# Sums of exponentials inverted per lane, and a new order of the opening, in a fused attention and MLP kernel

## The edit

One addition and one reciprocal per step over both lanes (128x2) become one of each per lane (128x1), with waits that count lanes. In the order by lags the first lane's operations stand 0.3 of a step before the second's. The lists `FIRST_PLACES` of all engines are replaced; they now name places for about 21 steps where they named them for about 27 to 29, and behind them the order by lags holds.

```diff
 # FIRST_PLACES["vector"]
-        "DEN": (28, 42, 57, 74, 95, 109, 119, 138, 151, 175, 194, 217, 239, 259, 283, 302, 316,
-            339, 360, 384, 400, 428, 443, 471, 489,),
-        "RDEN": (30, 43, 59, 76, 97, 112, 122, 140, 152, 176, 195, 218, 240, 260, 284, 306, 322,
-            341, 366, 385, 401, 434, 451, 472, 491,),
+        "DEN": (22, 35, 50, 51, 63, 64, 82, 83, 105, 108, 114, 115, 129, 137, 148, 157, 168, 173,
+            192, 193, 206, 222, 241, 247, 260, 268, 288, 295, 299, 307, 332, 334, 346, 358, 364,
+            372, 397, 408, 421, 423, 443, 446, 465, 472, 477, 488,),
+        "RDEN": (27, 37, 53, 55, 67, 68, 87, 89, 107, 110, 117, 118, 143, 145, 151, 159, 170, 174,
+            196, 198, 219, 224, 248, 249, 269, 270, 294, 296, 309, 319, 338, 345, 350, 361, 376,
+            378, 412, 419, 431, 432, 445, 449, 469, 485, 490, 493,),
...
@@ dve_order
-        out += [(lag(kind, s), (kind, s)) for kind in ("DEN", "RDEN")]
+        for lane in range(2):
+            out += [(lag(kind, s) + 0.3 * (lane - 1), (kind, 2 * s + lane)) for kind in ("DEN", "RDEN")]
@@ gpsimd, NORM
-                    pool.wait_ge(rden_ready, t // 2 + 1)
+                    pool.wait_ge(rden_ready, t + 1)
@@ scalar, EXP
                     if t >= 4:
-                        act.wait_ge(den_ready, t // 2 - 1)
+                        act.wait_ge(den_ready, t - 3)
@@ vector
                 elif kind == "DEN":
-                    s = op[1]
-                    dve.wait_ge(probs_ready, 2 * s + 2)
-                    if s:
-                        dve.wait_ge(rden_ready, s)
-                    nc.vector.tensor_scalar(den_eps[:, :, :], den[:, 2 * (s % 2):2 * (s % 2) + 2, :], EPS, None,
+                    t = op[1]
+                    dve.wait_ge(probs_ready, t + 1)
+                    if t >= 2:
+                        dve.wait_ge(rden_ready, t - 1)
+                    nc.vector.tensor_scalar(den_eps[:, t % 2, :], den[:, t % 4, :], EPS, None,
                                             ALU.add).then_inc(den_ready, 1)
                 elif kind == "RDEN":
-                    s = op[1]
-                    dve.wait_ge(den_ready, s + 1)
-                    if s >= 2:
-                        dve.wait_ge(normed, 2 * s - 2)
-                    nc.vector.reciprocal(rden[:, 2 * (s % 2):2 * (s % 2) + 2, :], den_eps[:, :, :]).then_inc(rden_ready, 1)
+                    t = op[1]
+                    dve.wait_ge(den_ready, t + 1)
+                    if t >= 4:
+                        dve.wait_ge(normed, t - 3)
+                    nc.vector.reciprocal(rden[:, t % 4, :], den_eps[:, t % 2, :]).then_inc(rden_ready, 1)
```

More of the change, by code:

```diff
@@ L227 @@
     "tensor": {
[20 rows of a table removed]
[17 rows of a table added]
     },
     "vector": {
-        "TOP": (0, 1, 3, 5, 7, 8, 10, 2, 4, 6, 9, 12, 14, 16, 11, 13, 15, 18, 20, 22, 24, 17, 19,
[20 rows of a table removed]
-        "DEN": (28, 42, 57, 74, 95, 109, 119, 138, 151, 175, 194, 217, 239, 259, 283, 302, 316,
-            339, 360, 384, 400, 428, 443, 471, 489,),
-        "RDEN": (30, 43, 59, 76, 97, 112, 122, 140, 152, 176, 195, 218, 240, 260, 284, 306, 322,
[7 rows of a table removed]
+        "TOP": (0, 1, 4, 6, 8, 10, 12, 2, 3, 5, 7, 9, 11, 14, 13, 16, 18, 20, 23, 25, 28, 15, 17,
[18 rows of a table added]
+        "DEN": (22, 35, 50, 51, 63, 64, 82, 83, 105, 108, 114, 115, 129, 137, 148, 157, 168, 173,
+            192, 193, 206, 222, 241, 247, 260, 268, 288, 295, 299, 307, 332, 334, 346, 358, 364,
+            372, 397, 408, 421, 423, 443, 446, 465, 472, 477, 488,),
@@ L281 @@
+        "RDEN": (27, 37, 53, 55, 67, 68, 87, 89, 107, 110, 117, 118, 143, 145, 151, 159, 170, 174,
[8 rows of a table added]
     },
     "scalar": {
[8 rows of a table removed]
-        "MASK": (12, 15, 25, 26, 35, 45, 49, 60, 64, 70, 81, 87, 93, 97, 107, 111, 120, 125, 138,
[3 rows of a table removed]
-        "EXP": (19, 20, 32, 33, 46, 47, 55, 63, 76, 79, 86, 94, 95, 100, 117, 118, 123, 131, 150,
[18 rows of a table removed]
[9 rows of a table added]
+        "MASK": (14, 15, 25, 26, 36, 39, 52, 61, 67, 74, 76, 83, 91, 97, 107, 112, 119, 125, 135,
+            144, 156, 172, 176, 190, 200, 207, 221, 227, 238, 246, 266, 270, 280, 288, 297, 302,
+            316, 329, 340, 343, 358, 365, 379, 383, 394, 404,),
@@ L314 @@
+        "EXP": (17, 18, 28, 29, 42, 44, 60, 62, 80, 81, 85, 87, 99, 101, 111, 115, 129, 134, 152,
[18 rows of a table added]
     },
     "gpsimd": {
[6 rows of a table removed]
-        "SHIFT": (11, 12, 18, 19, 25, 28, 33, 38, 46, 49, 53, 54, 59, 65, 69, 72, 78, 83, 90, 97,
-            102, 109, 115, 127, 130, 143, 153, 157, 164, 165, 179, 181, 190, 192, 200, 202, 210,
-            217, 223, 224, 235, 236, 247, 251, 258, 262, 271, 272, 279, 285, 291, 292, 297, 301,
-            308, 312, 319,),
-        "NORM": (16, 17, 24, 26, 31, 32, 43, 44, 55, 56, 63, 64, 67, 70, 80, 81, 87, 88, 105, 106,
[12 rows of a table removed]
+        "KR": (0, 2, 7, 10, 21, 30, 41, 42, 170, 177, 189, 196, 208, 220, 229, 249,),
@@ new lines @@
+        "QR": (1, 3, 4, 6, 16, 32, 40, 50, 51, 68, 72, 77, 90, 97, 128, 137, 169, 178, 179, 197,
+            207, 219, 227, 235, 258, 266,),
+        "WS": (5, 11, 12, 13, 23, 27, 24, 38, 34, 39, 35, 43, 56, 52, 64, 65, 74, 69, 75, 93, 95,
+            113, 107, 124, 118, 132, 130, 140, 144, 157, 145, 158,),
+        "SHIFT": (8, 9, 15, 17, 22, 26, 31, 37, 47, 49, 53, 54, 60, 63, 70, 71, 78, 85, 92, 94,
+            102, 112, 114, 119, 129, 138, 150, 151, 155, 161, 173, 181, 182, 187, 192, 202, 212,
+            213, 217, 221, 230, 234, 241, 244, 253, 255, 264,),
@@ L339 @@
+        "NORM": (14, 18, 25, 28, 33, 36, 44, 45, 55, 57, 58, 59, 73, 76, 79, 83, 88, 89, 104, 105,
[11 rows of a table added]
     },
     "sync": {
[7 rows of a table removed]
-        "RAW": (8, 20, 13, 22, 21, 26, 33, 32, 35, 45, 48, 51, 56, 59, 64, 60, 76, 73, 82, 74, 98,
[4 rows of a table removed]
-        "WSK": (28, 34, 31, 36, 37, 49, 44, 53, 57, 68, 77, 71, 78, 84, 83, 86, 96, 100, 105, 125,
[3 rows of a table removed]
-        "WIN": (88, -1, 119, -1, 122, -1, 134, -1, 139, -1, 157, -1, 158, 199, 201, 203, 214, 217,
-            218, 225, 234, 235, 236, 237, 249, 250, 252, 253, 259, 277, 279, 280, 282, 297, 299,
-            305, 308, 309, 315, 319, 321, 323, 324, 329,),
@@ L360 @@
-        "WOUT": (102, -1, 127, -1, 132, -1, 146, -1, 149, -1, 161, -1, 166, 168, 177, 180, 182,
-            187, 188, 197, 204, 205, 206, 219, 220, 221, 227, 231, 241, 246, 247, 251, 255, 257,
-            260, 261, 269, 270, 271, 272, 281, 285, 287, 288, 293, 294, 296, 300, 302, 303, 310,
-            316, 317, 318, 322, 325, 326, 327,),
-        "VS": (152, 172, 173, 181, 192, 195, 208, 209, 210, 228, 254, 258, 264, 290, 304, 306,),
-        "OUT": (223, 262,),
[9 rows of a table added]
+        "RAW": (13, 18, 16, 19, 23, 36, 30, 37, 44, 46, 45, 55, 52, 59, 64, 69, 76, 74, 82, 90, 99,
+            93, 103, 117, 119, 137, 133, 144, 146, 152, 147, 162,),
@@ L366 @@
+        "WSK": (22, 34, 29, 38, 47, 48, 60, 56, 62, 57, 78, 66, 85, 80, 87, 94, 100, 115, 113, 116,
[3 rows of a table added]
+        "WIN": (91, -1, 112, -1, 123, -1, 138, -1, 149, -1, 158, -1, 160, 176, 197, 198, 207, 220,
+            225, 226, 227, 233, 240, 247, 248, 252, 255, 256, 257, 273, 275, 279, 281,),
+        "WOUT": (122, -1, 135, -1, 143, -1, 145, -1, 154, -1, 159, -1, 170, 175, 177, 182, 189,
[3 rows of a table added]
+        "OUT": (253, 280,),
     },
```

## The computation

```python
def _attn_ref(q, k, v):                      # (4, 8, 576, 64)
    scores = scale * np.matmul(q, k.transpose(0, 1, 3, 2))
    kth = np.partition(scores, -32, axis=-1)[..., -32:-31]
    scores = np.where(scores >= kth, scores, -1000000000.0)
    scores = scores - np.max(scores, axis=-1, keepdims=True)
    attn = np.exp(scores)
    attn = attn / (np.sum(attn, axis=-1, keepdims=True) + 1e-09)
    return np.matmul(attn, v)
# x: (2304, 512), heads side by side
h = x @ w_in                                 # (512, 2048)
x = (h * (1.0 / (1.0 + np.exp(-h)))) @ w_out # (2048, 512)
a = x @ w1; b = x @ w2                       # (512, 1024) each
out = (a * b @ w3) @ w_out2
```

## Where the time went without the edit

| | |
|---|---|
| time, median of 3 runs | 1086.92 us (1085.43 to 1087.32) |
| the profiled execution | 1086.83 us, span 1085.0 us |
| TensorE (PE) busy | 1053.7 us, 97% |
| VectorE (DVE) busy | 927.1 us, 85% |
| ScalarE (ACT) busy | 770.6 us, 71% |
| GpSimd (POOL) busy | 627.7 us, 58% |
| granted TensorE clock | 0.998 of full |
| chain that ended last | PE 63%, DVE 23%, ACT 5%, issue 5%, POOL 3% |

### One profiled run, no edit

One profiled execution on the slowest core, in us unless ns is written; L12 is line 12 of the kernel. 1 busy time (PEld: TensorE's weight loads), 2 busy tenths in 40 slices (PEclk: granted clock), 3 DMA queues, 4 the chain that ended last, 5 costly groups with the idle time before them and its releaser, 6 DMA issues.

```text
span 1085.0 us, 24154 instructions
## 1 busy us (share of the span) xinstructions
PE 1053.7 (97%) x7880; PEld 980.5 (90%) x7880; DVE 927.1 (85%) x2035; ACT 770.6 (71%) x1896; POOL 627.7 (58%) x803
## 2 busy tenths in 40 slices
PE   7999889999999999999999999999999999999998
PEld 4555779999999999999999999999999999999997
DVE  6999999899998999999999999999999999981111
ACT  4888889777777777777767777777677777764221
POOL 4877999766545555666545566665554545543211
PEclk9999999999999999999999999999999999999999
DMA  8999997989973997699859976998589648963962
GB/s 312 339 301 364 334 330 274 314 325 369 350 258 133 378 328 259 219 356 385 286 163 334 335 273 209 345 384 301 173 305 333 249 149 304 324 220 122 358 221 78
DMA packets 113596, 309.09 MB, mean 285 GB/s; under 512 B 12608, under 2 KB 26944, under 8 KB 113472
## 3 DMA queue, kind: packets, MB, share of 16 engines
q1 hardware_dynamic: 113472, 307.55, 79.8%
HBM read 261.88 MB, written 45.61 MB: 283 GB/s over the span
## 4 chain that ended last, share of the span: by engine, by line
PE 63%; DVE 23%; ACT 5%; issue 5%; POOL 3%; DMA 0%; ACTq 0%; SPq 0%; DVEq 0%; POOLq 0%
DVE top L1053 9%; DVE rest L1055 8%; PE ps_h L1268 6%; PE ps_h L1270 6%; PE ps_h L1269 6%; PE ps_s L1155 5%; PE ps_x L1200 4%; PE ps_t L1170 4%; PE ps_y L1252 3%; PE ps_h L1230 3%; PE ps_h L1232 3%; PE ps_h L1231 3%; PE ps_y L1212 3%; PE ps_y L1254 3%; PE ps_y L1253 3%
## 5 line engine op out<-in xcount | busy, mean ns | idle before, releaser
L1053 DVE MAX8 top<-rest 128x8 f32<-128x576 f32 x432 | 314.6, 750 | 1.8
L880 POOL TENSOR_TENSOR g_lo<-gate,g_hi 128x256 fp32r<-128x256 f32 x216 | 159.3, 739 | 219.0 <-ACT g_hi L1018 218.6
L1055 DVE MATCH_REPLACE8 rest<-top,rest 128x576 f32<-128x576 f32 x288 | 213.6, 743 | 0.4
L1268 PE MATMUL ps_h<-x_hi,w_hi 128*128 128x256 f32 x576 | 165.4, 287 | 4.3 <-DVE x_lo L1110 4.3
L1252 PE MATMUL ps_y<-g_hi,wout 128*128 128x256 f32 x576 | 165.6, 288 | 1.9 <-POOL g_lo L880 1.8
L1230 PE MATMUL ps_h<-x_hi,win 128*128 128x256 f32 x576 | 165.5, 287 | 1.4 <-DVE gate L1092 1.1
L1270 PE MATMUL ps_h<-x_hi,w_lo 128*128 128x256 f32 x576 | 162.8, 283 | 0.0
L1254 PE MATMUL ps_y<-g_hi,wout 128*128 128x256 f32 x576 | 162.7, 282 | 0.0
L1269 PE MATMUL ps_h<-x_lo,w_hi 128*128 128x256 f32 x576 | 162.6, 282 | 0.0
L1232 PE MATMUL ps_h<-x_hi,win 128*128 128x256 f32 x576 | 162.6, 282 | 0.0
L1253 PE MATMUL ps_y<-g_lo,wout 128*128 128x256 f32 x576 | 162.5, 282 | 0.0
(11 more groups left out here) (84 smaller groups left out, 2781.9 us busy)
## 6 DMA issues: line engine op xcount, KB each, us to landing
win<-win_split SPq DMA_DIRECT2D x135, 512.0 KB, 6.4
wout<-wout_split SPq DMA_DIRECT2D x135, 512.0 KB, 5.3
wout<-w_dram SPq DMA_DIRECT2D x72, 512.0 KB, 4.6
k_split<-k_dram SPq DMA_DIRECT2D x64, 288.0 KB, 6.0
v_split<-v_dram SPq DMA_DIRECT2D x56, 320.0 KB, 6.0
v_dram<-v_split SPq DMA_DIRECT2D x32, 320.0 KB, 6.2
k_raw<-kT SPq DMA_DIRECT2D x32, 288.0 KB, 6.4
k_dram<-k_split SPq DMA_DIRECT2D x32, 288.0 KB, 6.5
```

What stands on the lines that cost most here:

```text
L880: nc.gpsimd.tensor_tensor(g_lo[:, n % NR, :], gate[:, n % NG, :], g_hi[:, n % NR, :].bitcast(F32), ALU.subtract).then_inc(g_split, 1)
L1053: nc.vector.max(best[:, 8 * n:8 * n + 8], sc if step == 0 else left).then_inc(topk_step[t % 2], 1)
L1055: nc.vector.match_replace(left, best[:, 8 * n:8 * n + 8], sc if step == 1 else left, BELOW_ALL).then_inc(topk_step[t % 2], 1)
L1268: nc.tensor.matmul(ps_h[:, n % 2, 0:UN], hi, x2_hi[:, c, :], start=(c == 0), stop=False)
```

## Forecast, written ahead of the run

TensorE was taken to set the time once the gated network runs, leaving the opening, where VectorE is full, to move. 1086.9 + 4 (VectorE's extra work) - 4.5 (less waiting, new order) = 1086.4 us, range 1080.5 to 1091.5 us.

## Timing with the edit

The edit cost 0.7% of the run time.

| | before | after |
|---|---|---|
| time, median of 6 runs | 1087.29 us (1085.43 to 1087.64) | 1094.43 us (1093.41 to 1097.06) |
| ratio, 95% interval | | 1.007 (1.006 to 1.008) |
| the profiled execution, span | 1086.83 us, 1085.0 us | 1094.7 us, 1092.9 us |
| TensorE busy / rest of the span | 1053.7 / 31.3 us | 1052.8 / 40.1 us |
| VectorE busy | 927.1 us | 926.2 us |

The account below looks back on a forecast made before the run.

Parts of the forecast that it names:

- -4.5 us: Gain of 3 to 6 us from shorter stall in the pair, an earlier first lane and the new order, little of it certain.
- The strongest way to the slow side: VectorE's extra work delays the first unit in full, the order gives nothing back, short steps add waits later: 1091 us.
- TensorE sets the time once it is full, so only the opening can move: From 500 to 600 us TensorE is busy 98.93 of 100 us; extra VectorE work there costs next to nothing.
- the split costs VectorE 0.28 us per step, 4 us in the opening: Added addition and reciprocal hold VectorE 0.28 us a step; some 14 opening steps without free time give about +4 us.
- 10 us of stall inside the pair's addition: Over 72 steps, additions averaging 310 ns against 0.17 us lose about 10 us, taken as waiting for both lanes.
- the new order may close part of 10.8 us of TensorE's idle time between 100 and 200 us: First lane's normalisation and transposes may start sooner and the new order fill TensorE's idle time; part of -4.5 us.

## Looking back

### Why the prediction was wrong

I forecast 1086.4 us, no change, and a range of 1080.5 to 1091.5 us. The kernel took 1094.43 us, ratio 1.007 (1.006 to 1.008).

**The main cause, which the prediction did not have.** It gave the new order of the lists only a possible gain, part of -4.5 us, and no cost. The new lists name a place for one store in the DMA queue (split values of a head of step 23) but none for the split on ScalarE and GpSimd that makes these values, which goes by its lag to 24.5 and 24.9 steps. The queue takes its list in order, stood 16.3 us at that store, and issued four weight chunks behind it late. TensorE then waited 6.9 us, and for 2.8 us behind the wait it ran at a granted clock of 0.50, the level of 1.2 GHz, which cost it some 1.3 us more. With this single place taken back the kernel took 1085.71 us, 8.7 us less, which is more than the whole loss of 7.1 us. With the place left and the split made earlier by 0.85 of a step it took 1089.69 us, and the wait for the chunk was gone. The diff held the evidence: the new lists end between steps 21 and 24, the old ones between 25 and 29, and I took the new order as something that "may close part" of TensorE's idle time, without asking of each list's last places whether what they wait for is named in the other lists too. The strongest way to the slow side, as I put it, was VectorE's extra work with an order that gives nothing back, at 1091 us: wrong in cause and too small.

**Step: TensorE sets the time once it is full, so only the opening can move.** Half right. From 500 to 600 us it was busy for 98.93 us before and for 98.96 us after, in spite of VectorE's 144 more instructions. But the big loss fell at 330 to 341 us, behind the opening, at the seam where named places end; and the version with the pair kept and its addition in another form won some time in the full stretch too (99.58 us busy from 500 to 600 us).

**Step: the split costs VectorE 0.28 us per step, 4 us in the opening.** Mis-sized. VectorE's busy time, 927.1 us before and 926.2 us after, does not show the cost, because the long additions went at the same time. With the pair kept and epsilon added by a reduction, none of which took more than 159 ns, VectorE was busy for 916.7 us; with the lanes split and side by side in the same order for 922.7 us, and in the changed kernel for 926.2 us. That is 0.08 and 0.13 us a step, not 0.28: the records of short operations that follow each other overlap. In time the two versions in the old order took 1080.12 and 1081.63 us, ratios 0.9939 and 0.9946, whose intervals overlap. So no cost of the split, 0.07% or 0.8 us by the ratios, is clear of noise, where I had put 4 us.

**Step: 10 us of stall inside the pair's addition, of which the split gives back 4.5 us together with the new order.** The 10 us were near, the cause wrong. I took the mean of 310 ns against a usual 0.17 us for a wait for both lanes. It was GpSimd: sixteen of the 72 additions took 0.45 to 1.49 us, 9.7 us more than usual ones, each beginning under a running GpSimd instruction and ending within 0.03 us of its end. The wait for both lanes is the separate 10.4 us idle time before the addition, and it stayed (10.8 us) in the version that kept the pair and changed the form, which yet gained 0.61%. One more column in each lane's addition brought the long ones back and took the split in the old order from 0.54% under the kernel before to 0.2% above it. So the split in the old order won 0.54%, 5.9 us, by leaving the form 128x2, and not by the first lane's earlier inverse. My two terms for it, +4 and -4.5 us, come to -0.5 us.

**Step: the new order may close part of 10.8 us of TensorE's idle time between 100 and 200 us.** It went the other way: idle time there grew from 10.8 to 13.7 us. With the store put back, the new order keeps TensorE busy for 177.44 of the first 200 us, against 182.29 us for split lanes in the old order; these took 1085.71 and 1081.63 us. Which operation loses it is open. Moving VectorE's second parts of the probabilities 3.5 places earlier, to cut TensorE's waits for them of 5.6 us, made it 1097.62 us. The new lists also lean on the first lane's early inverse: with both lanes' additions at the second lane's places the kernel took 1106.17 us, 2.0% more than with the store put back alone.

**The sum as the runs have it**, in ratios of 1087 us: split lanes in the old order -5.9 us; the new order with 0.3 of a step between the lanes, store put back, +4.3 us on top; the store named ahead of its values +9.1 us; together +7.5 us, against 7.1 us between the medians. These are steps of one chain of versions, so that they add up proves nothing; each stands on its own pair of runs. Within the second term the 0.3 of a step cost 0.3% in the old order and nothing that shows in the new one, so it is not split further. The forecast lacked losses of 13.4 us and had the gain of 5.9 us at 0.5 us; that it missed by only 8.0 us is luck, since the two errors offset each other in part.

### What to carry to other kernels

Where each engine has a fixed list, check after every change of the lists that an operation named near the end of one has its producers named in the others; a DMA queue that stands at one store holds every load behind it. When an instruction's mean is well above its median, look at the long ones one by one beside the other engines: an end that again and again falls together with another engine's end points to something the two share, and a run with another form of the instruction can test it. And try the smallest part of a change by itself in the old order, for here a gain of 0.6% lay inside a change that lost 0.7%.

### What the runs showed of the hardware

- A VectorE `tensor_scalar` from SBUF to SBUF over 128x2 float32 waits for a running GpSimd instruction to end: up to 1.49 us for an operation that otherwise takes 0.17 us. Over 128x1 it never did (144 of 144 at most 156 ns, 87 of them wholly under a running GpSimd instruction), nor did a reduction from 128x4 to 128x2 (72 of 72 at most 159 ns, 25 of them so). Of 81 additions over 128x2 that began under a GpSimd instruction in the version with 144 of them, one ended before it (176 ns); that GpSimd instruction had begun 0.05 us before the addition.
- The time of such a wait is counted as busy in the profile, not as idle: 22.3 us busy for 72 additions, against 10.9 us for 72 reductions in the same places.
- After TensorE's wait of 6.9 us the granted clock was 0.50 (1.2 GHz) for 2.8 us, and 0.99 behind that; it had fallen while the engine stood (0.72 on average from 334 to 341 us). A 128x512 matmul took 0.63 us there where 0.39 to 0.40 us is usual, and started 0.43 us after the one before it instead of 0.23 us.
- A second pair of small VectorE operations per step (128x1, records of some 145 and 160 ns each) added 0.08 us a step to VectorE's busy time beside the first pair and 0.13 us apart from it, not the sum of the two records.
